# Expert 0's second-half weight chunks loaded and split one per unit over four heads; the identity loaded once

## The edit

The identity is loaded once, into head 0's place of `turn_gate` (64 KB instead of 512 KB), and GpSimd copies it to the other seven places. The eight chunks are loaded one per unit over heads 1 to 4, each behind the next keys and queries, where before four were loaded together ahead of the bias rows of heads 1 and 2. GpSimd splits one chunk per unit, after it has scaled the outputs, where before it split two per unit ahead of the rests and the scaling. `early_weights` has eight chunks, so `EARLY_HEADS` is 4; the loop over the later heads starts at 5 instead of 3.

```diff
+        EARLY_HEADS = len(early_weights) // 2
...
+            def early_load(n):
+                if n >= SHORT_RING:
+                    sp.wait_ge(w2_done, n - SHORT_RING + 1)
+                sp.dma_start(stage[:, n % SHORT_RING, :], early_weights[n][0]).then_inc(stage_in[n % SHORT_RING], 16)
...
                 if u == 0:
-                    sp.dma_start(turn_gate[:, :, GATE:TURNED],
-                                 identity_dram.unsqueeze(1).broadcast_to([P, HEADS, P])).then_inc(turn_gate_in, 16)
-            for it in range(1, 3):
-                for n in range(SHORT_RING):
-                    if it == 2:
-                        sp.wait_ge(w2_done, n + 1)
-                    sp.dma_start(stage[:, n, :], early_weights[SHORT_RING * (it - 1) + n][0]).then_inc(stage_in[n], 16)
+                    sp.dma_start(turn_gate[:, 0, GATE:TURNED], identity_dram).then_inc(turn_gate_in, 16)
+            for it in range(1, EARLY_HEADS + 1):
                 bias_rows(it)
                 keys_queries(sp, it + 1, 0)
+                early_load(2 * it - 2)
                 values_rows(it, 0)
                 keys_queries(sp, it + 1, 1)
-                if it == 2:
-                    store_rows(sp, 0, 1)
+                early_load(2 * it - 1)
+                if it > 1:
+                    store_rows(sp, it - 2, 1)
                 values_rows(it, 1)
                 store_rows(sp, it - 1, 0)
-            with sp.Fori(3, HEADS - 1) as it:
+            with sp.Fori(EARLY_HEADS + 1, HEADS - 1) as it:
...
-            nc.gpsimd.tensor_copy(turn_gate[:, :, TURNED:], gate_w[:, :, GATE:]).then_inc(gate_placed, 1)
+            nc.gpsimd.tensor_copy(turn_gate[:, :, TURNED:], gate_w[:, :, GATE:])
             key_rests(1, 0)
             query_rests(1, 0)
+            pool.wait_ge(turn_gate_in, 16)
+            nc.gpsimd.tensor_copy(turn_gate[:, 1:, GATE:TURNED],
+                                  turn_gate[:, 0, GATE:TURNED].unsqueeze(1).broadcast_to([P, HEADS - 1, P])).then_inc(gate_placed, 1)
             token_bias(pool)
             pool.wait_ge(one_set, 1)
-            for it in range(1, 3):
+            for it in range(1, EARLY_HEADS + 1):
                 for u in range(2):
-                    n = SHORT_RING * (it - 1) + 2 * u
-                    early_chunk(n)
-                    early_chunk(n + 1)
                     rests_of_next(it, u)
                     scale_outputs(it - 1, u)
-            with pool.Fori(3, HEADS - 1) as it:
+                    early_chunk(2 * (it - 1) + u)
+            with pool.Fori(EARLY_HEADS + 1, HEADS - 1) as it:
```

## The computation

```python
# attention: batch 4, heads 8, sequence 576, head dimension 64
scores = q @ k.T / 8 + bias            # bias from log distances, a hidden layer of 32
attn = softmax(scores)
x = (attn @ v)  as [2304, 512]
# routing and experts: 8 experts, 512 -> 1024 -> 512
e_idx = argmax(x @ w_gate + modality_bias[modality_id]); gate = softmax value of e_idx
x = gate * (relu(x @ w1[e]) @ w2[e])
# dense block: 512 -> 768 -> 512
h = maximum(maximum(x @ w1, x @ w2), x @ w3)
out = h @ w_out
```

## Baseline

| | |
|---|---|
| time, median of 3 runs | 945.0 us (944.39 to 945.7) |
| profiled execution | 945.19 us, its span 943.4 us |
| TensorE busy | 883.6 us (94%) |
| VectorE busy | 540.2 us (57%) |
| ScalarE busy | 342.1 us (36%) |
| GpSimd busy | 329.0 us (35%) |
| moved by DMA | 121.59 MB, mean 129 GB/s |
| chain that ended last | PE 68%, DVE 11%, issue 7%, DMA 4%, POOL 4%, ACT 3% |

### Its profile

How to read it: one execution, slowest core, us unless ns; L and a number is a source line. 1 busy time by engine, 2 the same in 40 slices (tenths; PEclk the granted TensorE clock), 3 DMA queues, 4 the chain that set the end, 5 groups by cost and what they waited for, 6 DMA issues and landing times.

```text
span 943.4 us, 25032 instructions
## 1 busy us (share of the span) xinstructions
PE 883.6 (94%) x9803; PEld 757.7 (80%) x9803; DVE 540.2 (57%) x1008; ACT 342.1 (36%) x750; POOL 329.0 (35%) x346
## 2 busy tenths in 40 slices
PE   6877889989998799999999999999999999999998
PEld 3456667777777578888888888889999999999997
DVE  7986989999996764444444654454424142233231
ACT  7974767877775234220002231243010101111000
POOL 0237664324421598640003672776310202010100
PEclk9987999999999899999999999999999999999999
DMA  4779777887766786630002561563110102000001
GB/s 159 271 230 282 197 196 197 207 233 205 196 161 214 262 268 210 192 112 23 24 23 75 165 208 34 159 187 124 50 51 12 57 1 67 1 34 1 34 1 34
DMA packets 71611, 121.59 MB, mean 129 GB/s; under 512 B 26648, under 2 KB 30888, under 8 KB 69496
## 3 DMA queue, kind: packets, MB, share of 16 engines
q1 hardware_dynamic: 47336, 74.50, 27.2%
q10 hardware_dynamic: 18784, 30.56, 11.0%
q0 software_dynamic: 5424, 15.58, 5.0%
HBM read 93.71 MB, written 26.90 MB: 128 GB/s over the span
## 4 chain that ended last, share of the span: by engine, by line
PE 68%; DVE 11%; issue 7%; DMA 4%; POOL 4%; ACT 3%; SPq 1%; DVEq 1%; ACTq 1%; POOLq 0%
PE moe_banks L1573 24%; PE moe_banks L1528 13%; PE moe_banks L1494 13%; PE moe_banks L1590 8%; PE o_ps L675 4%; DVE hid L153 4%; DVE pT L787 3%; POOL slots L1302 3%; PE s_ps L639 2%; PE moe_banks L1512 2%; DVE probs L775 2%; DMA bias<-bias_table 1%; PE moe_banks L1476 1%; DMA bias_table<-staged 1%; DMA x_behind<-x_rows_by_tile,source 1%
## 5 line engine op out<-in xcount | busy, mean ns | idle before, releaser
L1302 POOL TENSOR_TENSOR slots<-x_tok,slots 128x512 fp32r<-128x512 f32 (+1 forms) x116 | 140.8, 1250 | 152.7 <-ACT slots L1393 152.5
L1573 PE MATMUL moe_banks<-yT,slots 128*128 128x384 f32 x1080 | 193.2, 334 | 0.0
L1573 PEld LDWEIGHTS moe_banks<-yT,slots 128*128 128x128 f32 x1080 | 187.9, 188 | 0.5
L1393 ACT CAST slots<-x_tok 128x512 fp32r<-128x512 f32 (+1 forms) x116 | 67.6, 602 | 242.9 <-PE moe_banks L1494 125.1
L1494 PE MATMUL moe_banks<-slots,xT 128*128 x600 | 144.9, 397 | 1.5 <-POOL slots L1302 0.9
L1528 PE MATMUL moe_banks<-slots,hT 128*128 x600 | 140.4, 390 | 1.0 <-POOL slots L1302 0.6
L829 ACT ACTIVATE probs<-probs,negmax 128x576 f32<-128x576 f32 x144 | 111.1, 772 | 61.2 <-DVE negmax L775 59.9
L1528 PEld LDWEIGHTS moe_banks<-slots,hT 128*128 128x128 f32 x600 | 112.5, 188 | 24.8 <-issue 1.6
L1494 PEld LDWEIGHTS moe_banks<-slots,xT 128*128 128x128 f32 x600 | 111.7, 190 | 25.0 <-issue 2.2
L775 DVE CUSTOM_DVE_ANT_0 probs<-s_ps,bias 128x576 f32<-128x576 f32 x144 | 103.4, 751 | 23.7 <-PE s_ps L639 14.4
L675 PE MATMUL o_ps<-pT,v_raw 32*64 32x160 f32 (+1 forms) x4608 | 98.6, 296 | 13.0 <-issue 6.0
(11 more groups left out here) (185 smaller groups left out, 1016.8 us busy)
## 6 DMA issues: line engine op xcount, KB each, us to landing
x_tok<-in_moe_w ACTq DMA_DIRECT2D x96, 256.0 KB, 3.1
v_raw<-in_v SPq DMA_DIRECT2D x64, 288.0 KB, 5.5
bias_table<-staged SPq DMA_DIRECT2D x36, 296.0 KB, 2.8
bias<-bias_table SPq DMA_DIRECT2D x32, 288.0 KB, 5.9
result_rows<-y SPq DMA_DIRECT2D x25, 256.0 KB, 2.0
q_raw<-in_q SPq DMA_DIRECT2D x16, 320.0 KB, 4.0
k_raw<-in_k SPq DMA_DIRECT2D x16, 288.0 KB, 3.1
x_tok<-in_moe_w ACTq DMA_DIRECT2D x24, 192.0 KB, 2.5
```

The costliest lines, as they stand in the source:

```text
L1302: nc.gpsimd.tensor_tensor(rest, raw(n, rows), near.bitcast(F32), ALU.subtract).then_inc(part_done(e, part)[0], 1)
L1393: nc.scalar.copy(near, raw(n, rows)).then_inc(near_done, 1)
L1573: last = nc.tensor.matmul(u_ps[m], final_weight(far, slots, m, d, a, f), yT[:, c, d, :], start=(d == 0 and k == 0), stop=(d == KD - 1 and ...
```

## Timing with the edit

New time over old: 0.9970, so close to no change.

| | before | after |
|---|---|---|
| time, median of 13 runs each, side by side | 944.75 us (943.58 to 949.16) | 942.6 us (940.05 to 945.45) |
| ratio, 95% interval | 1 | 0.9970 (0.9957 to 0.9982) |
| profiled execution | 945.19 us, its span 943.4 us | 940.05 us, its span 938.3 us |

The kernel became faster by 0.3%: 2.8 us of 945, with 1.7 to 4.1 us in the interval (the two medians alone lie 2.2 us apart). The profiled execution of after is the fastest of its 13, so the two traces differ by 5.1 us, more than the change is worth; the traces say what happened where, the ratios how much it brings.

The account below looks back on a forecast made before the run. The prediction took the chain of waits between VectorE and TensorE, taking turns in heads 1 to 4, as the pace. Bias tile 1.3 plus excess 5.2 less 1.5 for staying stalls gave 5.0 us off: 940.0 us, range 937.0 to 943.3.

Parts of the forecast that it names:

- The collision between splits and inversions: Heads 1 and 2: GpSimd's splits run across VectorE's inversion of the sums; four units pay about 0.8 us each.
- the 5.2 us of excess: Three chunk-carrying units from 95.78 to 142.10 us take 46.3 us instead of 41.1, put down to splits and transfers.
- The four later splits miss it too: With one chunk per unit behind the scaling, the four later splits also miss VectorE's inversion; no size of its own.
- The bias tile: Head 1's first bias tile comes 1.28 us late behind chunks and identity; should go whole, 1.3 us in the sum.
- less 1.5 for issue stalls of the first pass that stay: TensorE's waits for instructions, taken as late behind data, go only in part; 1.5 us of the excess stays.
- The identity's copy by GpSimd costs nothing: GpSimd's copy falls into time in which it waits; TensorE needs the result some microseconds later: no cost.
- The way to a slower kernel: Chunk lands late or splits still meet inversions, in eight units: four more at 0.9 us, 948.5 us; chance slower 0.05.

## Looking back

### Why the gain came, and why it was about half the forecast

The forecast was 5.0 us faster (940.0 us, range 937.0 to 943.3); measured were 2.8 us (942.6 us, ratio 0.9970). Its direction and range held, its size did not.

**Main cause.** Two effects, of similar size as far as the intervals tell, which add up. The identity's 448 KB less in the queues: with this part alone the kernel took 0.9983 of the time before (1.6 us). And GpSimd's splits no longer running across VectorE's inversion of the sums: with all loads as before and the second split of each unit merely held back until after the inversion, 0.9988 (1.1 us, interval 0.9974 to 1.0001). Both together, with the weight chunks still loaded four at a time, gave 0.9967 (3.1 us), all that the full change gives. The second effect's own interval touches 1; that it is real rests also on the traces, where the four inversions went from 0.81 to 1.25 us down to 0.13, and the three units from 95.78 us on from 46.32 to 44.04 us. Beyond TensorE's stalls, these units are 2.4 us too long in the two traces in which splits meet every inversion, and 0.2 to 0.3 us in the five in which they meet none.

The halves of the change itself overlap. Its weights part alone brought 2.4 us (0.9975) and its identity part alone 1.6 us (0.9983), 4.0 together, where both brought 2.8. That fits the spread of the loads doing part of the identity's work, as it alone also removed the wait for head 1's bias tile, but the intervals are too wide to show it.

**The collision between splits and inversions: mechanism right, size somewhat too large.** The forecast took 0.8 us for each of four units as being on the path. Only three of the four lie in the 5.2 us of excess that its sum used; the first lies in front of them and was in no term. VectorE's idle time and small operations between its last transposition and the next add shrank by 0.64, 0.29, 0.75 and 0.84 us, 2.5 in all: in the unit at 105 us, VectorE won 0.92 us on the inversion and then waited 0.70 us for TensorE's scores, which had been hidden behind it. Over whole executions, holding the split back brought 1.1 us (interval -0.1 to 2.5). "The four later splits miss it too" was right: all inversions up to head 4 took 0.13 us.

**The bias tile: right in the rows, wrong as a price of its own.** The 1.28 us that VectorE waited for a bias tile of head 1 went, as forecast. But they share their place with a stall of TensorE: in the kernel with only the split held back there was no such wait, but TensorE had stood 3.14 us for instructions just before. So the 1.3 us can't be added as if they stood alone. The smaller identity's whole saving was 1.6 us, and the stalls at this place were 1.4 us shorter in the mean of four traces with it than in the mean of four without it.

**The step that failed: "less 1.5 for issue stalls of the first pass that stay".** The forecast had an excess of 5.2 us in the three units behind 95.78 us and left 1.5 of it. In the kernel after 4.1 us are left. The stalls in these units were already 2.8 us in the kernel before (1.35 + 1.06 + 0.40), and they are 3.7 us after (1.95 + 0.20 + 1.16 + 0.40). The forecast took them for instructions that come late behind data, which fewer bytes would shorten. But in the longest of them the queues moved only 20 GB/s before (1.35 us) and 14 GB/s after (1.95 us). Spreading the loads did not shorten it: the three kernels that spread them had 1.75 to 1.98 us there, the five that load in fours 1.35 us four times and 0.33 once. In the trace of after the stalls of the first two heads gave back 0.56 + 0.60 + 0.10 = 1.3 us of what was won, and the new one 0.20, beside the 1.26 us stall that went.

That they are fetches of instructions, and of the first pass only (the first time that TensorE runs the loop's instructions), is read from this. Each stands inside a run of matmuls that waits for no semaphore. In the eight traces each of the 26 stalls of 0.5 us or more between 78 and 125 us ends 1.2 to 1.6 us after a packet of an instruction queue had landed, and that packet had taken 1.0 to 1.6 us, whether the queues moved 14 or 403 GB/s in the stall. And between 125 and 280 us, where the loop goes over heads 2 to 7, the instruction queue that moved 49 packets of together 0.80 MB in the whole span moved none, and no such stall occurs. The Trainium skill ("Runtime: NRT & Kernel Launch", the section on instruction fetch mechanics) says that instructions come in blocks of 16 KiB over a queue of the sequencer's own; 0.80 MB in 49 packets agrees. At the longest stall the packet took 1.4 us both times, but TensorE ran out of work 1.4 us after its start in the kernel before and 0.65 us after it in the kernel after. What starts such a fetch, and why it came 0.8 us later relative to TensorE's work, was not settled, and no run was made that moves it.

**The identity's copy by GpSimd costs nothing: right.** It took 1.00 us at 80.91 us, and GpSimd then waited 2.55 us for the routing's table of `modality_id` all the same.

**The way to a slower kernel, that splits still meet the inversions, now in eight units: it did not come about**, at one chunk per unit. (Four more collisions at 0.9 us on 945.0 are 948.6 us, not the 948.5 forecast.) When the split operations of the first four chunks were done twice over, one of four inversions was hit again (0.89 us), and the kernel took 0.9987 of the time before.

**Why one pair of traces misleads here.** Runs of one kernel spread over 5 us (940.05 to 945.45 after the change), and the mean granted clock goes with it: of 52 runs of the kernel before, 6 at a mean clock of 0.983 took 947.8 us on average, 8 at 0.987 took 945.1. The profiled execution of after was the fastest of 13, and its 5.1 us against the kernel before would have seemed to confirm the forecast of 5.0. About 0.5 us of them were there at 71 us, hardly after the change's first transfer was issued, and 1.1 us came behind the heads, where nothing was changed.

### What to carry to other kernels

- A small operation of VectorE that takes several times its usual duration next to a GpSimd operation, and ends with it, may be waiting for it, as here (0.72 to 1.25 us instead of 0.13). Holding the GpSimd work back by 0.5 to 2.1 us removed this; it took one wait, no new order of loads. Count as won only what the next operation of VectorE does not then wait for another engine.
- If a ring of buffers is emptied more slowly, its loads must be spread too when they are issued in order with urgent ones: here loads in fours with splits in ones cost 5.7 us.
- Before an "issue" stall inside a run of matmuls is put down to data, read the bytes per second in the stall itself: the one that the forecast wanted to shorten stood beside 20 GB/s, and grew with the loads spread.
- Take a pair of traces apart by stretch before believing its difference: 1.6 of 5.1 us lay outside the stretch in which the change acts.

### What the hardware showed that was not expected

In some traces TensorE's granted clock fell again after it had stood for instructions. In the traces, TensorE was at 2.4 GHz (1.00) when it stood, and part of the work behind ran at 1.2 GHz (0.50). Busy time by stretch, of the kernel with the doubled split operations, in which TensorE stood 1.98 us until 101.36:

```profile
96.00:100.00 4.00, 3.38 (x136) 2.83 (x125) 3.77 (x9) 3.84 (x11) 2.49 (x2) 1.00 0.68 149
100.00:104.00 4.00, 2.64 (x56) 2.14 (x63) 1.68 (x3) 0.66 (x2) 3.84 (x8) 0.80 0.61 197
104.00:108.00 4.00, 3.93 (x120) 3.03 (x108) 2.82 (x7) 1.42 (x3) 3.72 (x3) 0.77 0.11 37
102.60:105.60 3.00, 3.00 (x57) 2.29 (x57) 2.12 (x4) 0.87 (x2) 2.84 (x3) 0.50 0.60 223
```

Its timeline of TensorE shows the price: 48 value matmuls took 1.90 us where the kernel after has 1.09, and 12 score matmuls 1.47 us instead of 1.06. In the kernel after, with a stall of 1.95 us at the same place, the clock stayed at 1.00. In head 0's second unit the clock was 0.50 behind stalls of 1.71, 2.15 and 3.14 us (identity alone, weights alone, split held back) and 1.00 behind those of 1.61 us in the kernel before and 2.17 us in the kernel after. So the length of the stall alone does not decide it; what does was not tried. That it is behind the spread of the times is plausible, as the mean clock goes with them, but not shown.
